# Exponent arguments of units 2 and 3 from stored floors instead of maxima spread by TensorE

### Which function is being tuned?

```python
m_new = np.maximum(f_gate[:, :, t] + m, i_gate[:, :, t])
f_stab = np.exp(f_gate[:, :, t] + m - m_new)
i_stab = np.exp(i_gate[:, :, t] - m_new)
C = f_stab * C + i_stab * einsum('bhd,bhe->bhde', vt, kt)
n = f_stab * n + i_stab * kt
y[:, :, t] = sigmoid(o_gate) * (C @ qt) / max(abs(n . qt), 1)
...
x = y.reshape(1536, 320)
h = x @ w_in                       # 320 -> 2048
x = (h * sigmoid(1.702 * h)) @ w_out
p = probs / probs.sum(-1)
out = sum over e of p[:, e] * (relu(x @ w1[e]) @ w2[e])    # 4 experts of 1024
```

### What was edited?

TensorE's maxima stay for units 0 and 1; units 2 and 3 read their floors from device memory like the units after them, with ARGS stages for them in GpSimd's list. Four groups of two filler matmuls stand where MAXIMA_A and MAXIMA_B of units 2 and 3 stood. SyncE issues unit 3's floors, carries, queries and keys ahead of block 1's up weights instead of behind them. The load of unit 4's floors now waits for the exponents of unit 2, since the two share a buffer.

```diff
 ALONE_PE = ((0, VALUES_A), (1, MAXIMA_A), (0, VALUES_B), (1, SCORE), (0, STATE), (1, MAXIMA_B),
-            (1, VALUES_A), (2, MAXIMA_A), (0, TRANSPOSE), (1, VALUES_B), (2, SCORE), (1, INTER), (1, STATE), (2, MAXIMA_B),
-            (2, VALUES_A), (3, MAXIMA_A), (1, TRANSPOSE), (2, VALUES_B), (3, SCORE), (2, INTER), (2, STATE), (3, MAXIMA_B),
+            (1, VALUES_A), (2, WARM), (0, TRANSPOSE), (1, VALUES_B), (2, SCORE), (1, INTER), (1, STATE), (2, WARM),
+            (2, VALUES_A), (2, WARM), (1, TRANSPOSE), (2, VALUES_B), (3, SCORE), (2, INTER), (2, STATE), (2, WARM),
             (3, VALUES_A), (4, WARM), (2, TRANSPOSE), (3, VALUES_B), (3, INTER), (3, STATE), (4, SCORE),
             (5, WARM), (3, TRANSPOSE), (6, WARM))
...
-ALONE_POOL = ((0, KEYS), (0, LO, UP_PART, 0), (1, CARRIED), (0, LO, UP_PART, 1), (1, KEYS), (0, LO, UP_PART, 2),
+ALONE_POOL = ((0, KEYS), (0, LO, UP_PART, 0), (1, CARRIED), (2, ARGS), (1, KEYS), (0, LO, UP_PART, 1), (3, ARGS), (0, LO, UP_PART, 2),
               (0, LO, DOWN_PART, 0), (2, CARRIED), (2, KEYS), (0, LO, DOWN_PART, 1), (1, LO, UP_PART, 0),
...
+SPREAD = 2
...
         def next_scores(u):
-            if u >= UPG:
-                if u >= UPG + 2:
+            if u >= SPREAD:
+                if u >= SPREAD + 2:
                     sp.wait_ge(exp_done, 2 * (u - 1))
                 load_floors(u)
...
         next_unit(2)
+        next_scores(3)
         load_up(1)
-        next_unit(3)
+        next_values(3)
         next_scores(4)
         load_up(2)
...
             if stage in (EXPS_A, EXPS_B):
                 half = int(stage == EXPS_B)
-                if u < UPG:
+                if u < SPREAD:
                     act.wait_ge(max_done, 2 * u + half + 1)
                 else:
-                    act.wait_ge(arg_done, u - UPG + 1)
+                    act.wait_ge(arg_done, u - SPREAD + 1)
...
-                              MAX[half][:, j * P:(j + 1) * P] if u < UPG else negB[:, s, h * P:(h + 1) * P], ACT.Exp,
+                              MAX[half][:, j * P:(j + 1) * P] if u < SPREAD else negB[:, s, h * P:(h + 1) * P], ACT.Exp,
...
             if stage == ARGS:
-                pool.wait_ge(neg_in[s], 16 * ((u - UPG) // 2 + 1))
+                pool.wait_ge(neg_in[s], 16 * ((u - SPREAD) // 2 + 1))
```

### What did one profiled run look like?

The page is one execution under the profiler, slowest core; times in us unless marked ns, Lnnn a source line. Parts: engine busy times, 40 slices in busy tenths (PEclk is TensorE's granted clock), DMA queues, the critical chain, the costliest instruction groups (busy, mean ns, idle before and its releaser), DMA issues.

```text
span 598.6 us, 9323 instructions
## 1 busy us (share of the span) xinstructions
PE 592.9 (99%) x3754; PEld 536.5 (90%) x3759; DVE 253.7 (42%) x550; ACT 167.7 (28%) x361; POOL 175.9 (29%) x123
## 2 busy tenths in 40 slices
PE   8999999999999999999999999999999999999998
PEld 7978999989999899989999999999899999999997
DVE  4654435553545655463333333333333333333332
ACT  5555454344441632121111111111111111111110
POOL 3775776144542246640320221123200000000000
PEclk9999999999999999999999999999999999999999
DMA  7892312131100122301011011011100000000012
GB/s 245 275 357 80 103 69 101 36 103 69 35 1 1 54 97 97 141 1 49 6 44 54 1 44 54 1 44 54 44 1 1 0 1 1 0 1 1 0 45 89
DMA packets 10832, 35.89 MB, mean 60 GB/s; under 512 B 1448, under 2 KB 3400, under 8 KB 10792
## 3 DMA queue, kind: packets, MB, share of 16 engines
q1 hardware_dynamic: 10792, 35.32, 17.1%
HBM read 33.25 MB, written 2.06 MB: 59 GB/s over the span
## 4 chain that ended last, share of the span: by engine, by line
PE 97%; DMA 1%; ACT 0%; issue 0%; DVE 0%; SPq 0%; DVEq 0%; ACTq 0%
PE bank L525 14%; PE bank L527 14%; PE bank L526 14%; PE bank L517 11%; PE bank L518 11%; PE bank L516 11%; PE bank L513 6%; PE bank L514 6%; PE bank L480 3%; PE bank L457 2%; PE bank L489 2%; DMA qk<-qk_d 1%; PE bank L498 1%; PE bank L577 1%; PE bank L466 1%; PE bank L506 0%
## 5 line engine op out<-in xcount | busy, mean ns | idle before, releaser
L525 PE MATMUL bank<-dn_hi,g_lo 128*128 128x320 f32 x576 | 179.1, 311 | 0.0
L527 PE MATMUL bank<-dn_hi,g_hi 128*128 128x320 f32 x576 | 178.0, 309 | 0.0
L526 PE MATMUL bank<-dn_lo,g_hi 128*128 128x320 f32 x576 | 177.9, 309 | 0.0
L755 ACT ACTIVATE g_hi<-bank 128x512 fp32r<-128x512 f32 x96 | 57.4, 598 | 272.0 <-PE bank L518 272.0
L932 DVE SCALAR_TENSOR_TENSOR g_lo<-bank,g_hi 128x512 fp32r<-128x512 f32 x96 | 66.2, 691 | 117.7 <-ACT g_hi L755 117.5
L517 PE MATMUL bank<-xT,up_lo 128*128 128x512 f32 x288 | 112.3, 390 | 0.0
L518 PE MATMUL bank<-xT,up_hi 128*128 128x512 f32 x288 | 112.3, 390 | 0.0
L516 PE MATMUL bank<-xT,up_hi 128*128 128x512 f32 x288 | 112.2, 390 | 0.0
L525 PEld LDWEIGHTS bank<-dn_hi,g_lo 128*128 128x128 f32 x576 | 108.2, 188 | 1.2
L526 PEld LDWEIGHTS bank<-dn_lo,g_hi 128*128 128x128 f32 x576 | 108.2, 188 | 1.0
L527 PEld LDWEIGHTS bank<-dn_hi,g_hi 128*128 128x128 f32 x576 | 108.1, 188 | 0.0
(11 more groups left out here) (111 smaller groups left out, 546.4 us busy)
## 6 DMA issues: line engine op xcount, KB each, us to landing
up_raw<-up_d SPq DMA_DIRECT2D x12, 768.0 KB, 5.4
dn_raw<-down_d SPq DMA_DIRECT2D x12, 640.0 KB, 4.1
kvo<-kvo_d SPq DMA_DIRECT2D x12, 488.0 KB, 3.5
negB<-floors_d SPq DMA_DIRECT2D x8, 512.0 KB, 3.8
qk<-qk_d SPq DMA_DIRECT2D x24, 160.0 KB
carB<-carries_d SPq DMA_DIRECT2D x20, 80.0 KB
out_d<-acc SPq DMA_DIRECT2D x2, 640.0 KB, 3.3
out_d<-acc SPq DMA_DIRECT2D x4, 160.0 KB, 2.2
```

The source lines that it names most:

```text
L525: mm(dst[:, 0:DM], g_lo[:, par, f, toks], dn_hi[s][:, f, :], start=f == 0, stop=False)
L526: mm(dst[:, 0:DM], g_hi[:, par, f, toks], dn_lo[s][:, f, :], start=False, stop=False)
L527: last = mm(dst[:, 0:DM], g_hi[:, par, f, toks], dn_hi[s][:, f, :], start=False, stop=f == NF - 1)
L755: go(g_hi[:, j % 2, f, :], UPB[f][:, :], ACT.Relu).then_inc(hi2_done, 1)
```

### How long did it take before?

| what | before |
|---|---|
| median of 3 runs | 605.28 us |
| lowest and highest run | 600.44 and 605.65 us |
| profiled execution: its own time | 600.64 us |
| profiled execution: span | 598.6 us |
| TensorE busy | 592.9 us (99%) |
| GpSimd busy | 175.9 us (29%) |
| ScalarE busy | 167.7 us (28%) |
| queue of loads and stores | 35.32 MB, 17.1% of 16 engines |
| share of TensorE in the chain that ended last | 97% |

### What was expected?

TensorE was taken as the chain, with its first 38 us passed on to the end. Loads +1.9, GpSimd +0.5 and spreads -2.0 gave +0.4 us, no change: 603 us, from 598.8 to 607.5.

### What happened to the run time?

Run time went up by 1.8%.

| what | before | after |
|---|---|---|
| median | 603.72 us (4 runs) | 613.55 us (4 runs) |
| lowest and highest run | 600.44 and 605.65 us | 611.08 and 613.93 us |
| ratio to before, 95% interval | | 1.0184, 1.0143 to 1.0225 |
| profiled execution, span | 598.6 us | 609.1 us |
| first feed-forward matmul starts | 38.45 us | 48.91 us |

The kernel became slower by 1.8%. The spans differ by 10.5 us, and the first feed-forward matmul starts 10.46 us later; the whole loss is made in the stretch that the change touches.

The account below looks back on a forecast made before the run.

Parts of the forecast that it names:

- The added floors make unit 2's scores 1.9 us later.: Unit 2's floors, 512 KB at about 270 GB/s, occupy the queue 1.9 us ahead of its awaited queries and keys.
- GpSimd's two more maskings and late floors cost TensorE 0.5 us.: GpSimd's two more maskings, 1.10 us each, and floors landing after 6.2 us make TensorE wait 0.5 us.
- Each spread that is replaced gives TensorE 0.68 us back, 2.0 us behind the wait.: Two fillers (0.44 us) for a 1.12 us spread free 0.68 us of TensorE; three spreads behind the wait give 2.0 us.
- The sum, 1.9 + 0.5 - 2.0, is +0.4 us.: Later scores plus waiting for GpSimd minus time given back, in TensorE's first 38 us: +0.4 us, called no change.
- The strongest way to the slower side: Late unit 3 floors hold GpSimd's stage for unit 2's carried queries; recurrences slip, about 609 us; slower by over 1%: 0.07.
- The runs of before lie 5.2 us apart, more than all terms.: Run times of the kernel before differ by 5.2 us, more than every term; the time was put between them, 603 us.

### Why was the prediction wrong?

The change made the kernel slower by 1.8%, 613.55 against 603.72 us, where no change was forecast (603 us, at most 607.5). The main cause is TensorE's clock: in the changed kernel it was granted at half, 1.2 instead of 2.4 GHz, from about 21 to 41 us and again from 45 to 48 us, in a stretch in which TensorE sets the pace (busy for 4.67 us or more of every 5 from 25 us on). Two parts of the change bring that about, and both were shown; the kernel before took 600.52 us and 600.65 us (medians) beside these runs, on the two chips used. With the change's loads alone, the floors and their new order, and all of TensorE's spreads of maxima in place, the kernel took 614.79 us; with ten fillers, matmuls whose result nobody reads, in the wait that these loads make, 603.10 us. With the four spreads replaced by two fillers each and no load changed it took 607.09 us; with five fillers each, 600.21 us. And the whole change with ten fillers in the wait and five at each place took 602.21 us at full clock.

- *The added floors make unit 2's scores 1.9 us later.* The size came out, 2.21 us (21.24 instead of 19.03 us, after a wait of 2.26 us for their queries and keys), in part by luck: 1.40 us of it were there when SyncE issued the first load of carries (12.16 against 10.76 us), ahead of any added load, because the store of the carries landed later. From that issue to the scores it was 8.27 us before and 9.08 us after, so in this pair of profiles 0.8 us are left for the added loads, where the forecast has 1.9.
- *GpSimd's two more maskings and late floors cost TensorE 0.5 us.* About right: with the clock held at full, the only wait of TensorE put down to GpSimd was 0.29 us.
- *Each spread that is replaced gives TensorE 0.68 us back, 2.0 us behind the wait.* Too large even at full clock. With only the wait filled, the time from unit 2's scores to unit 3's scores, all of it at full clock, went from 6.84 us before (19.03 to 25.87 us) to 6.32 us (20.23 to 26.55 us): 0.52 us for two spreads, where the forecast has 1.36. TensorE then waited for VectorE instead (0.33 us for the outputs of unit 1, for one).
- *The sum, 1.9 + 0.5 - 2.0, is +0.4 us.* This is the step that failed. It prices a wait by its length, and counts the time of a spread as a cost that can only be given back. Both hold at a constant clock alone, and the clock, which is not among the terms, was put at nothing. At full clock the sum is not far off: the changed kernel with only the wait filled took 601.03 and 602.14 us in two runs at a mean clock of 1.000, 0.5 and 1.6 us above before. But the changed kernel was not at full clock. From unit 2's scores to the first feed-forward matmul TensorE took 27.67 us instead of the 19.42 us of before; this 8.25 us and the 2.21 us of later start are the 10.46 us of the loss. With the change's loads alone, a wait of 1.91 us cost 14.3 us, and 2.5 us once fillers stood in it (603.10 - 600.65).
- *The strongest way to the slower side, late floors that hold GpSimd's stage for unit 2's carried queries, at 609 us.* The side was right and the mechanism wrong: the load of unit 3's floors did hold GpSimd for 2.90 us, but with the same loads and maskings at full clock the kernel stood 1.6 us above before.
- *The runs of before lie 5.2 us apart, more than all terms.* True, but it was read as noise. Of 35 later runs of the kernel before, 26 were at a mean clock of 1.000 and took 599.54 to 601.69 us; two others, at 0.992 and 0.989, took 605.09 and 607.44 us. So the kernel before loses the clock too in some executions; whether it did in the runs of before that the forecast had is not on record.

The page before held what the sum left out: a clock of 9 in all 40 slices, in a stretch whose list of stages already paid for fillers that nobody reads. The Trainium skill, "TensorE: Matmul & The Clock Gate", section "HAM oscillation — how this bites in real kernels", describes this order of events for waits on a DMA between groups of matmuls: the engine falls back to half rate, and the next group starts slow. The trace agrees on the order: 1.00 before the wait of 2.26 us, 0.82 in its last full microsecond, 0.50 behind it. In the Trainium skill's case the waits last about 3 to 5 us, and about 1.67 us at half rate follow each. Here waits of 1.91 and 2.26 us were enough, and about 20 us at half clock followed; for this kernel the trace decides.

### What carries over to other kernels?

Where TensorE's records show a full clock in a stretch of small matmuls, work that looks superfluous there may be what holds the clock: before taking it out, price the stretch at half clock as well, with the durations of the same groups at either level from the trace. When a load is put ahead of one that TensorE is already waiting for, count not only the wait but what runs behind it, or stand fillers in the wait. Replace work by fillers of the same length first: where the time stays, as here (600.21 against 600.65 us), what shorter fillers then lose (607.09 us) is the clock's doing and not that of the work removed.

### What did the runs show of the hardware that was not expected?

- The clock did not come back while TensorE went on with the attention's matmuls. In the changed kernel the profile shows it busy for 5.00 of 5.00 us from 30 to 35 us, at a granted clock of 0.50, and with the loads alone likewise, the spreads among them.
- Each rise stood in or behind a run of four to six filler matmuls: the changed kernel's four at 38.41 us (0.94 in the microsecond from 41 us) and its fillers up to 48.9 us (1.00 from 48 us), and five at 22.39 us in the kernel before with five fillers for each of the four spreads (0.82 from 25 us). But not each such run brought a rise: four at 32.05 us in the changed kernel with only the wait filled, and four at 33.38 us with two fillers for each spread and no load changed, left the clock at 0.50 until 39 us at least. What decides between the two stays open.
- The clock can fall without a long wait: with the wait filled and two fillers at each place it fell at 29 us, behind listed waits of at most 0.45 us. With the change's loads alone it fell a second time at 48 us (1.00 in the microsecond before, 0.50 in that from 48 us), with no listed wait since 22 us.
- The landing of one store varied by over 2 us from profile to profile, and the loads behind it with it. The store of the carries, with the same list of loads ahead of it, landed 2.1, 4.0 and 4.7 us after its issue in three profiles with the loads of before; unit 2's scores could start at 19.03, 18.47 and 19.70 us there. In the latest of the three the clock fell although the fillers were as long as the spreads; that such landings are behind the slower runs of the kernel before was not tried.
